# Reordering the weight work of a mixture layer's first token pass, and plain products for its very last unit

## What was changed

In the first pass, GpSimd's order within a unit becomes `first_lo`, `sums`, `second_lo`, where it was `first_lo`, `second_lo`, `sums`. VectorE's four sums of the next unit's second layer are no longer made ahead of the six additions of token tiles, but one behind each of the first four additions (not in the very first unit). ScalarE's `first_hi` of the unit after next moves behind two of the four relus of the hidden part. In one unit, `second_hi` goes behind the scaling by the gate.

In the last unit of the last pass, the second layer is made as 36 plain products of 512 columns in six banks, instead of 63 folded ones of 256. So GpSimd forms no combinations of hidden blocks there, but only four low parts; VectorE reads each of the six tiles once, and the seven folded products of the third tile of the unit before lie between them. The three stores at the end were four.

```diff
--- before.py
+++ after.py
@@ -489,6 +491,19 @@
             if t == 2:
                 return 10 + i + 1
             return 2 * t + i + 1 if i < 2 else 4 + t + 1 if i == 2 else 6 + 2 * t + i - 2
+
+        def final(p, e, s):
+
+            return p == PASSES - 1 and isinstance(e, int) and e == E - 1 and s == UE - 1
+
+        def end_part(j):
+
+            t = j % (TH // 2)
+            if j < TH // 2:
+                return t, (G3, G22), z_rest[PASSES - 1][:, t, 0:DM]
+            return t, (G11, G12), z_half[PASSES - 1][:, t, :]
+
+        end_ps = [bank[6], bank[7], *bank[0:4]]
 
         def g_block(s, part, a):
 
@@ -706,16 +721,14 @@
                         second_again(*before(p, e, s))
             second_again(PASSES - 1, E - 1, UE - 1)
             last, t0 = PASSES - 1, (PASSES - 1) * TH
-            V = fold_number(last, E - 1, UE - 1)
-            sp.wait_ge(z_ready, 3 * (last - 1) + 2)
-            store(z_rest[last][:, 0:2, 0:DM], t0, 2)
-            sp.wait_ge(q_read, V * 15 + after_read(3, 1))
+            sp.wait_ge(z_ready, 3 * last)
+            sp.wait_ge(end_read, 3)
+            store(z_rest[last][:, :, 0:DM], t0, 3)
+            sp.wait_ge(end_read, 5)
             store(z_half[last][:, 0:2, :], t0 + 3, 2)
-            sp.wait_ge(z_ready, 3 * last)
-            store(z_rest[last][:, 2:3, 0:DM], t0 + 2, 1)
-            sp.wait_ge(q_read, V * 15 + after_read(3, 2))
+            sp.wait_ge(end_read, 6)
             store(z_half[last][:, 2:3, :], t0 + 5, 1)
-            sp.wait_ge(out_sem, (2 * (PASSES - 1) + 4) * 16)
+            sp.wait_ge(out_sem, (2 * (PASSES - 1) + 3) * 16)
 
 
         @block.gpsimd
@@ -858,10 +871,10 @@
 
                 V = unit_number(p, e, s)
                 first_lo(V, s)
+                if not ends:
+                    sums(V + 1, (s + 1) % UE, e * (UE // 2) + (s + 1) // 2)
                 if not (isinstance(V, int) and V == 0):
                     second_lo(V - 1, (s - 1) % UE)
-                if not ends:
-                    sums(V + 1, (s + 1) % UE, e * (UE // 2) + (s + 1) // 2)
 
             sums(0, 0, 0)
             for s in range(UE):
@@ -895,6 +908,11 @@
                 wait_alone(pool, raw_done, V * 4 + 2)
                 low(G22, r22)
                 wait_alone(pool, raw_done, V * 4 + 3)
+                if final(p, e, s):
+                    low(G3, r21)
+                    pool.wait_ge(raw_done, V * 4 + 4)
+                    low(G12, r12).then_inc(s_split, 1)
+                    return
                 combine(G3, r11, r21, ALU.subtract)
                 combine(G1, r21, r22, ALU.add)
                 wait_alone(pool, sums_done, V * 4 + 2)
@@ -1147,23 +1165,45 @@
                                      start=(k < 2 and part == 0 and w is fh), stop=(part == 1), skip_group_check=(k > 1))
                 done.then_inc(q_done, 1)
 
+            def end_product(j):
+
+                F, s = fold_number(PASSES - 1, E - 1, UE - 1), UE - 1
+                t, blocks, _ = end_part(j)
+                if j == 0:
+                    pe.wait_ge(f_back[s % 2], fetched(PASSES - 1, E - 1, s) * 16 + 16)
+                    pe.wait_ge(s_split, F + 1)
+                if j < 2:
+                    pe.wait_ge(q_read, F * 15 - 15 + after_read(4, 1))
+                if j == 2:
+                    pe.wait_ge(raw_done, F * 4 + 4)
+                for n, a in enumerate(blocks):
+                    for part, w in ((0, fh), (0, fl), (1, fh)):
+                        rows = w[s % 2][:, 2 * n:2 * n + 2, :].rearrange("p h d -> p (h d)")
+                        done = pe.matmul(end_ps[j][:, :], g_block(s, part, a)[:, t * P:(t + 1) * P], rows,
+                                         start=(n == 0 and part == 0 and w is fh), stop=(n == 1 and part == 1))
+                done.then_inc(end_done, 1)
+
             def folded_step(p, e, s):
 
                 unit, last = (p, e, s), isinstance(e, int) and e == E - 1 and s == UE - 1
                 old = None if p == 1 and isinstance(e, int) and e == 0 and s == 0 else before(p, e, s)
                 V, opens, q = unit_number(p, e, s) + 1, last, p + 1 if last else p
-                more = not (last and p == PASSES - 1)
-                if more:
-                    hidden_opens(p, e, s + 1)
+                if final(p, e, s):
+                    for k in range(3):
+                        for n in ((0, 1, 2), (3, 4), (5, 6))[k]:
+                            folded_product(n, 2, old)
+                        end_product(k)
+                    for k in range(3, TH):
+                        end_product(k)
+                    return
+                hidden_opens(p, e, s + 1)
                 for k in range(4):
-                    if more:
-                        hidden_part(k, V, s + 1, q, opens)
+                    hidden_part(k, V, s + 1, q, opens)
                     if old:
                         for n in ((0, 1, 2), (3, 4), (5, 6), ())[k]:
                             folded_product(n, 2, old)
-                if more:
-                    for k in range(4, OPS):
-                        hidden_part(k, V, s + 1, q, opens)
+                for k in range(4, OPS):
+                    hidden_part(k, V, s + 1, q, opens)
                 for some in ((0, 1, 2), (3, 4), (5, 6)):
                     for t in range(2):
                         for n in some:
@@ -1251,8 +1291,6 @@
                         folded_step(p, e, s)
                 for s in range(UE):
                     folded_step(p, E - 1, s)
-            for k in range(OPS):
-                folded_product(k, 2, (PASSES - 1, E - 1, UE - 1))
 
 
         @block.scalar
@@ -1387,14 +1425,13 @@
                 if not (isinstance(V, int) and V == 0):
                     act.wait_ge(u2_out, V)
                 copy(p1[:, :], at1).then_inc(p1_out, 1)
-                operands(0)
-                if middle:
-                    middle()
-                operands(1)
+                operands(0, 1)
                 act.wait_ge(c22_out, V + 1)
                 act.activation(gh[:, r, 1, 1, :], at6, ACT.Relu).then_inc(gh_done, 1)
                 act.wait_ge(p_done, V * OPS + 5)
                 act.activation(gh[:, r, 0, 0, :], at1, ACT.Relu).then_inc(gh_done, 1)
+                if middle:
+                    middle()
                 operands(2)
                 act.wait_ge(c21_out, V + 1)
                 act.activation(gh[:, r, 1, 0, :], at7, ACT.Relu).then_inc(gh_done, 1)
@@ -1438,6 +1475,8 @@
                 hi(at1, G22)
                 keep(at1, 1)
                 act.wait_ge(c21_out, V + 1)
+                if final(p, e, s):
+                    hi(at7, G3)
                 keep(at7, 2)
                 act.wait_ge(c12_out, V + 1)
                 hi(at5, G12)
@@ -1458,8 +1497,7 @@
             def folded_step(p, e, s):
 
                 last = isinstance(e, int) and e == E - 1
-                if last and s == UE - 1 and p == PASSES - 1:
-                    sums_hi((p, e, s))
+                if final(p, e, s):
                     return
                 new = (p, e, s + 1) if s < UE - 1 else (p + 1, 0, 0) if last else (p, e + 1, 0)
                 folded_hi(new, (p, e, s), p + 1 if last and s == UE - 2 and p < PASSES - 1 else None)
@@ -1481,7 +1519,8 @@
                     hidden_hi(V + 1, s + 1, None if start else following, 1 if before_last else None)
                     if start:
                         following()
-                    second_hi(V + 1, s + 1)
+                    if not (isinstance(V, int) and V == UE):
+                        second_hi(V + 1, s + 1)
                 if start:
                     act.wait_ge(negm_done, 1)
                     act.activation(gate[:, :, :], gate[:, :, :], ACT.Exp, bias=rmax[:, 1:2]).then_inc(gate_exp, 1)
@@ -1757,14 +1797,15 @@
                 dve.wait_ge(gh_done, V * 4 + 4)
                 low(at5, 0, 1).then_inc(gl_done, 1)
 
-            def second_sums(V, s, pairs):
+            def second_sum(V, s, pairs, k):
 
                 raw2 = fw[s % 2]
-                wait_alone(dve, f_in[s % 2], pairs * 16 + 16)
-                for n, o, a, b in ((0, V1, W12, W11), (1, V3, W22, W12), (1, V2, W22, V1), (3, V4, W21, V2)):
-                    if n:
-                        wait_alone(dve, t_chain, V * 4 + n)
-                    dve.tensor_tensor(raw2[:, o, :], raw2[:, a, :], raw2[:, b, :], ALU.subtract).then_inc(t_chain, 1)
+                n, o, a, b = ((0, V1, W12, W11), (1, V3, W22, W12), (1, V2, W22, V1), (3, V4, W21, V2))[k]
+                if n:
+                    wait_alone(dve, t_chain, V * 4 + n)
+                else:
+                    wait_alone(dve, f_in[s % 2], pairs * 16 + 16)
+                dve.tensor_tensor(raw2[:, o, :], raw2[:, a, :], raw2[:, b, :], ALU.subtract).then_inc(t_chain, 1)
 
             def add_tile(e, s, V, t):
 
@@ -1805,10 +1846,22 @@
 
             def complete(p, t):
 
```

(46 more changed lines are left out.)

## The computation

```python
def _moe2_ref(x, w_gate, w1, w2) -> np.ndarray:
    N, D = x.shape
    E = w_gate.shape[1]
    logits = x @ w_gate
    logits = logits - logits.max()
    P = np.exp(logits)
    for _ in range(8):
        P /= P.sum(1, keepdims=True) + 1e-09
        P /= P.sum(0, keepdims=True) + 1e-09
        P *= N / E
    out = np.zeros((N, D), dtype=np.float32)
    for e in range(E):
        h = np.maximum(x @ w1[e], 0.0)
        ye = h @ w2[e]
        out += P[:, e:e + 1] * ye
    return out.astype(np.float32)
```

## Baseline

| | before |
|---|---|
| median of 3 runs | 2123.47 us |
| the profiled execution, its own time | 2122.0 us |
| its span | 2120.3 us |
| PE busy | 2022.1 us (95%) |
| POOL busy | 1430.3 us (67%) |
| DVE busy | 1476.4 us (70%) |
| ACT busy | 822.2 us (39%) |
| mean granted TensorE clock | 0.982 |
| chain that ended last | PE 71%, POOL 11%, DVE 6%, ACT 6%, issue 6% |
| idle of PE before L1185 (second layer of the first pass) | 73.8 us, 65.5 of them for DVE z_sb L1782 |

### Its profile

How to read it: one execution, slowest core, us unless ns; L and a number is a source line. 1 busy time by engine, 2 the same in 40 slices (tenths; PEclk the granted TensorE clock), 3 DMA queues, 4 the chain that set the end, 5 groups by cost and what they waited for, 6 DMA issues and landing times.

```text
span 2120.3 us, 43222 instructions
## 1 busy us (share of the span) xinstructions
PE 2022.1 (95%) x13528; PEld 1926.9 (91%) x13528; DVE 1476.4 (70%) x3154; ACT 822.2 (39%) x1763; POOL 1430.3 (67%) x1755
## 2 busy tenths in 40 slices
PE   8999999999989888888889999999999999999998
PEld 6999999999778777777778999999999999999997
DVE  8877778655775566556656777777777777777776
ACT  7665656444333233232323333333334333333332
POOL 5554545565667776767786777777787777777775
PEclk9999999999999999999999999999999999999999
DMA  5534434222666656666667666666666766666663
GB/s 146 138 104 127 121 105 115 81 78 97 229 263 233 249 232 262 237 256 232 242 267 294 260 259 234 250 243 241 250 235 224 293 240 246 246 239 252 233 261 116
DMA packets 132004, 446.91 MB, mean 211 GB/s; under 512 B 27952, under 2 KB 61232, under 8 KB 119600
## 3 DMA queue, kind: packets, MB, share of 16 engines
q1 hardware_dynamic: 131600, 445.14, 57.4%
q10 hardware_dynamic: 288, 0.30, 0.0%
HBM read 323.24 MB, written 122.16 MB: 210 GB/s over the span
## 4 chain that ended last, share of the span: by engine, by line
PE 71%; POOL 11%; DVE 6%; ACT 6%; issue 6%; POOLq 0%; DVEq 0%; ACTq 0%
PE bank L1078 24%; PE bank L1146 23%; PE bank L1011 9%; PE bank L1018 9%; POOL fhl L852 7%; DVE fw L1767 3%; ACT fhl L1261 2%; PE bank L1185 2%; PE bank L1002 1%; PE bank L964 1%; POOL ew L835 1%; POOL ew L837 1%; POOL ew L833 1%; POOL ew L832 1%; ACT ehl L1261 1%
## 5 line engine op out<-in xcount | busy, mean ns | idle before, releaser
L1078 PE MATMUL bank<-xh,ehl 128*128 128x384 f32 x2688 | 733.9, 336 | 2.8 <-issue 2.8
L1078 PEld LDWEIGHTS bank<-xh,ehl 128*128 128x128 f32 x2688 | 490.6, 188 | 7.8 <-issue 5.0
L1078 PE MATMUL bank<-xl,ehl 128*128 128x384 f32 x1344 | 450.3, 335 | 0.0
L1803 DVE SCALAR_TENSOR_TENSOR z_half<-bank,gate,z_half 128x256 f32<-128x256 f32 (+1 forms) x564 | 322.6, 572 | 57.6 <-PE bank L1146 45.5
L1185 PE MATMUL bank<-fhl,gh 128*128 128x512 f32 x768 | 263.5, 427 | 73.8 <-DVE z_sb L1782 65.5
L759 POOL TENSOR_TENSOR wl<-stage,wh 128x256 fp32r<-128x256 f32 x256 | 203.5, 816 | 130.8 <-ACT wh L1261 129.6
L1146 PE MATMUL bank<-fhl,accr 128*128 128x256 f32 x2016 | 262.2, 283 | 5.2 <-DVE z_half L1803 4.5
L1146 PE MATMUL bank<-fhl,gs 128*128 128x256 f32 x2016 | 263.2, 283 | 3.6 <-DVE z_rest L1803 1.8
L1146 PEld LDWEIGHTS bank<-fhl,accr 128*128 128x128 f32 x2016 | 256.9, 191 | 6.0 <-issue 6.0
L1185 PEld LDWEIGHTS bank<-fhl,gh 128*128 128x128 f32 x768 | 154.5, 206 | 118.7 <-DVE z_sb L1782 77.8
L1146 PEld LDWEIGHTS bank<-fhl,gs 128*128 128x128 f32 x2016 | 256.5, 191 | 5.6 <-issue 4.7
(11 more groups left out here) (151 smaller groups left out, 3788.7 us busy)
## 6 DMA issues: line engine op xcount, KB each, us to landing
ehl<-kept SPq DMA_DIRECT2D x64, 1792.0 KB, 8.9
fhl<-kept SPq DMA_DIRECT2D x64, 1792.0 KB, 7.7
kept<-ehl SPq DMA_DIRECT2D x32, 1792.0 KB, 5.7
kept<-fhl SPq DMA_DIRECT2D x32, 1792.0 KB, 6.8
stage<-in_moe_w_in_dram SPq DMA_DIRECT2D x64, 256.0 KB, 2.5
stage<-in_moe_w_out_dram SPq DMA_DIRECT2D x64, 256.0 KB, 2.6
fw<-in_moe_w_dram SPq DMA_DIRECT2D x32, 512.0 KB, 3.4
ew<-in_moe_w_dram SPq DMA_DIRECT2D x32, 256.0 KB, 2.8
```

Of the source, the lines that this page charges most:

```text
L1078: done = pe.matmul(ps, w[r][:, a, kc, :], x[:, b, kc, :], start=(first and kc == 0 and w is eh and x is xh), stop=(kc == 1 and w is el), s ...
L1803: dve.scalar_tensor_tensor(out=z, in0=ps, scalar=weight, in1=z, op0=ALU.mult, op1=ALU.add).then_inc(q_read, 1)
```

## Timing with the edit

The kernel now needs 1.8% less time.

The changed kernel takes 2083.89 us, the median of 4 runs (2083.12 to 2084.62), against 2122.94 us for the kernel before (4 runs, 2119.62 to 2125.05): ratio 0.9817, 95% interval 0.98 to 0.9834, that is 39 us less. The profiled execution took 2084.62 us, its span is 2082.9 us, the mean granted clock 0.99.

What follows compares the result with a forecast made beforehand. The first pass was taken as bound by a ring of waits through VectorE, ScalarE and GpSimd, not by TensorE. 2123 less 39 us there and 8 us at the end gave 2076 us, 2028 to 2092 in 8 of 10 cases.

Steps and rivals of the forecast that it cites:

- a ring of engines: First pass: waits circle through VectorE's four sums, ScalarE's rounding, GpSimd's low parts (5.6 us) and sums (3.3 us); TensorE idles 2.4 us a unit.
- a new ring: First pass: SyncE's first-layer load, issued behind the second-layer write, waits for GpSimd's low parts, now behind sums needing an earlier load; 17.6 us.
- The sum: Whole kernel: 2123 us less 39 us in the first pass and 8 us at the end, giving 2076 us.
- the way from the write's issue to the landed load: First pass: 8.3 us, from 6.8 us for the write to land and about 1.5 us for the load behind it.
- a ring of 17.6 us: First pass, each unit: 5.6 + 0.2 + 8.3 + 3.3 + 0.2 us through low parts, write, load and sums; 1.4 us saved.
- 39 us in the pass: First pass: about 1.3 us saved in each of 30 units, the first units being otherwise bound.
- The end: End of the program: without GpSimd's last combinations TensorE goes on some 5 us earlier and the last tile waits less; 8 us taken.
- The way to the other side: First pass: landing of 11 us instead of 8.3 under denser traffic, ring 20.3 us, 2157 us in all; slower given 0.03.
- The way to a larger gain: First pass: load not held up behind the write, TensorE's whole idle time of 77 us goes; about 2038 us or a little less.
- the sums' place between the additions: First pass: VectorE's sums slipping between the tile additions named as part of what cuts the old ring; no separate size.

## Review

### Why the gain came, and why it was smaller than forecast

The main cause of the measured gain: in the first pass, GpSimd makes the first layer's sums ahead of the second layer's low parts. With that one change in the kernel before, the time fell from 2121.27 to 2094.58 us, 26.7 of the 39 us. The plain products in the very last unit alone brought 8.0 us (2113.27 us). The two together are 34.7 us; the 39 us of the whole change leave some 4 us for the new orders of VectorE and ScalarE (37.4 us, if 2121.27 us is taken for the kernel before there too, leave some 3), the difference of numbers that each scatter by 1 to 4 us. By the traces it is less: the first pass ended 28.7 us earlier with GpSimd's order alone and 30.2 us earlier with the whole change.

**That the first pass was bound by a ring of engines, and that the change cuts it: right.** Before the change TensorE idled 73.8 us at that pass's second layer, and the ring ran through VectorE's sums, ScalarE's rounding and GpSimd's two pieces of work. With all parts of the change except GpSimd's order the kernel took 2118.61 us, some 5 us more in the first pass than before: VectorE's sums, spread over the additions, then come later in a ring that is still closed. In one turn of each trace, ScalarE's rounding of the second layer ended 8.6 us after GpSimd's last sum, and 8.3 us before the change.

**That a new ring limits the gain: right, and it is the cause of a gain of 39 us where about 106 were to be had.** SyncE issues a first layer's load behind the write of the second layer's parts; the write waits for GpSimd's low parts, these now follow the sums of the next first layer, and those sums wait for the load of one turn earlier. The chain of waits after the change gives 39% of its stretch to the landing of that load and none to TensorE. The order of issue was tested directly: with the load issued ahead of the write and nothing else changed, the kernel took 2015.67 us (0.9493 of the kernel before), a unit fell to 15.5 us, and the chain held TensorE alone from 850 to 950 us. The same edit in the kernel before left it at 2120.23 us against 2121.25, so the load was not the limit until the new order made it one. Before the change SyncE issued the load 4.7 to 6.5 us behind the write, held for TensorE, and with the new order of GpSimd 1.0 to 1.5 us behind it. What was not separated is whether the late issue, behind the wait for the low parts, or the slow landing behind the write matters more; issuing the load earlier takes away both.

**The sum was mis-sized in one term: the way from the write's issue to the landed load.** The forecast took 8.3 us, the write's 6.8 us of before and 1.5 us for the load behind it, for a ring of 17.6 us and 39 us in the pass. Measured were 9.1 us: the write took 7.3 us to land, 0.5 more than before, and the last piece of the load landed 1.8 us after it. Counted by issues, it is 3.0 us until SyncE began to issue the third piece and 6.1 us from there to its landing. The ring is 5.6 + 0.2 + 9.2 + 3.2 = 18.2 us, with 0.1 us to the sums' start in the 9.2. Eighteen units in the middle of the pass do start every 18.2 us, where they started every 19.1 us: 0.85 us a unit (14.5 us in 17 steps), and not the 1.3 us that the sum took. The Trainium skill, DMA: Bandwidth & Descriptors, section "Queues, rings and completion order", says that each DMA engine consumes the descriptors of a ring in order. The trace agrees: the 256 KB load took 7.2 us behind the write and 2.7 us ahead of it. Over 30 units the difference would be 0.45 x 30 = 13.5 us; the whole pass missed its 39 us by only 9, at 30.2 us. The first eight units gave 9.8 us, more than the middle's pace, though the forecast left two of them out as otherwise bound; the seventeen steps of the middle gave 14.5 us and the rest 5.9 us (starts of the units' second layers in the two timelines). That this part of the sum came out so near is in part luck: what the first units give was not worked out.

**The end, TensorE going on earlier as GpSimd has less to form: right.** 8 us were forecast, 8.0 us measured by the timed kernel with only the end changed, 7.4 us read between the two traces. The last unit's low parts are ready 3.0 us after TensorE began the unit before, instead of 10.3 us.

**The way to the other side, a landing of 11 us under denser traffic, did not happen.** The landing of the whole load took 9.1 us from the write's issue at 263 GB/s.

**The way to a larger gain, about 2038 us if the load isn't held up, did not happen either, and was sized too small.** The forecast counted TensorE's idle time alone, 2.4 us a unit. With the load ahead of the write the time was 2015.67 us, and the unit fell from 19.1 to 15.5 us: the 78 matmuls, busy 131.21 / 617 x 78 = 16.6 us before, became shorter as well.

**What the forecast left out: the worth of VectorE's and ScalarE's new orders.** It named the sums' place between the additions as part of what opens the ring. In the changed kernel the two engines' new orders are worth about 4 us or less. They count only once the load is out of the way: with the load ahead of the write and VectorE and ScalarE as before, the time was 2045.01 us, and 2015.67 us with their new orders, 29 us apart, because the sums then delay the first addition, and with it the bank that TensorE needs for its fourth tile. Which of the two engines' orders gives these 29 us was not separated; the chain of waits names VectorE's sums. The gap between what the two orders gave here and there is the common way of such changes: a shortened path shows only as far as the next longest one allows.

### What to carry to other kernels

When an order of work is changed on one engine, follow the new order through the queue that issues the transfers: an in-order issue queue makes each load wait for whatever the write in front of it waits for, and a load that stood off the path can come to stand on it. Read the profile after a reordering for a new ring even when the time fell; here the loads' place was worth 68 us after the change and nothing before it. An edit that tests as worthless in one kernel (the load's place before, VectorE's and ScalarE's orders after) may be worth tens of microseconds once another ring is open.

### What the runs showed of the hardware

- The issue of a piece of the first layer's load lasted 0.37 to 0.44 us on SyncE's queue in the kernel before (755 to 800 us), issued 4.7 us or more behind a write of 1792 KB. In the kernel after it lasted about 1.2 us for the second and third piece, issued 1.6 and 3.0 us behind such a write:

```profile
772.34 1.19 SPq L616 DMA_DIRECT2D a<-in_moe_w_dram  x1
773.72 1.17 SPq L619 DMA_DIRECT2D ew<-in_moe_w_dram  x1
776.43 0.37 SPq L641 DMA_DIRECT2D kept<-ehl  x1
```

- VectorE's sum of two 128x256 tiles lasted between 0.41 and 1.08 us in the kernel after (67 of them from 700 to 1000 us, median 0.68). The Trainium skill, SBUF — State Buffer, section "SBUF: two separate sides", says that an operation of VectorE with two SBUF inputs and one of GpSimd exclude each other at a shared pair of ports. The spread would fit, as GpSimd works through most of this time; no run took GpSimd's work away, so it isn't shown. Two much longer sums point the same way. With the load ahead of the write one lasted 8.38 us and, with VectorE's and ScalarE's old orders beside it, one lasted 6.66 us (982.66 to 989.32 us). Each began while GpSimd was at work, lasted as long as GpSimd's operations followed each other without a pause that the trace shows, and ended 0.1 us after GpSimd's first pause of 0.18 us. VectorE and then GpSimd, in the first of these traces:

```profile
962.21 8.38 DVE L1814 TENSOR_TENSOR fw<-fw 128x256 f32<-128x256 f32 x1
...
959.64 4.52 POOL L801 TENSOR_TENSOR xt<-acc 128x192 f32<-128x192 f32 x8
964.11 4.84 POOL L863 TENSOR_TENSOR ehl<-ew,ehl 128x256 fp32r<-128x256 f32 x7
968.89 0.74 POOL L851 TENSOR_TENSOR ew<-a,ew 128x256 f32<-128x256 f32 x1
969.57 0.74 POOL L852 TENSOR_TENSOR ew<-ew,a 128x256 f32<-128x256 f32 x1
970.49 0.73 POOL L854 TENSOR_TENSOR ew<-ew 128x256 f32<-128x256 f32 x1 [0.18 <-POOL ew L852]
```

- The granted clock of 850 to 1000 us was 0.95 of full speed (2.4 GHz) before, with TensorE busy 131.21 us, 0.97 after with 135.60 us, and 0.98 with the load ahead of the write and 144.08 us. Fewer and shorter stalls went with a higher clock. The sum of the forecast left this out for the first pass.
